# Another order of matmuls into the same PSUM banks: low-weight products with the second half first, scores by query part instead of by key group

## The diff under test

In the MLP the two matmuls with the low part of the weights now take the second half first. Together with the order of the four before them, three matmuls in a row write the bank of the second half, and the last one and the first two of the next product write that of the first half. In the scores the loops are exchanged: the high queries go through the three groups of keys, then the low queries through them in reverse; the order within the very first tile, where keys arrive in parts, stays. The number of matmuls, their operands and the place of every wait stay as they are.

```diff
--- before.py
+++ after.py
@@ -663,15 +663,20 @@
                 if dst is ps_s and not first:
                     pe.wait_ge(s_free.sem, s_free.more())
                 heads = ((0, FULL), (1, FULL)) if TILES[k] is None else (TILES[k],)
-                for gi in range(NG):
-                    if apart:
+                if apart:
+                    for gi in range(NG):
                         pe.wait_ge(first_split.sem, first_split.more())
+                        for q, first_q in ((qt_hi, True), (qt_lo, False)):
+                            done = mm(dst[:, gi], q[:, 0, 0:P], kt[:, 0, gi * SC:(gi + 1) * SC],
+                                      start=first_q, stop=not first_q)
+                else:
                     for par, t in heads:
-                        keys = kt[:, par, gi * SC:(gi + 1) * SC]
                         cols = slice(t * P, (t + 1) * P)
-                        end = par == heads[-1][0]
-                        mm(dst[:, gi], qt_hi[:, par, cols], keys, start=par == heads[0][0], stop=False)
-                        done = mm(dst[:, gi], qt_lo[:, par, cols], keys, start=False, stop=end)
+                        for q, groups in ((qt_hi, range(NG)), (qt_lo, reversed(range(NG)))):
+                            for gi in groups:
+                                done = mm(dst[:, gi], q[:, par, cols], kt[:, par, gi * SC:(gi + 1) * SC],
+                                          start=par == heads[0][0] and q is qt_hi,
+                                          stop=par == heads[-1][0] and q is qt_lo)
                 done.then_inc(s_full.sem, 1)
 
             def transposes(k, freed=None):
@@ -749,7 +754,7 @@
                         for half in range(2):
                             mm(dst[:, half], wh, x_h[:, half], start=start, stop=False)
                             mm(dst[:, half], wh, x_l[:, half], start=False, stop=False)
-                        for half in range(2):
+                        for half in (1, 0):
                             done = mm(dst[:, half], wl, x_h[:, half], start=False, stop=stop)
                     if sem is not None:
                         done.then_inc(sem.sem, 1)
```

## What the kernel has to compute

```python
def _attn_ref(q, k, v):
    q_pool = q.reshape(B, H, S // 2, 2, D).mean(axis=3)
    scores = np.matmul(q_pool, k.transpose(0, 1, 3, 2)) / np.sqrt(D)
    attn = np.exp(scores - np.max(scores, axis=-1, keepdims=True))
    attn = attn / (np.sum(attn, axis=-1, keepdims=True) + 1e-09)
    return np.matmul(attn, v)

def _moe_ref(x, w_in, w_out):
    h = x @ w_in
    return (np.maximum(h, 0.0) + np.log1p(np.exp(-np.abs(h)))) @ w_out

def _moe2_ref(x, w_gate, w_val, w_out, rms_g):
    xn = x / np.sqrt(np.mean(x * x, axis=-1, keepdims=True) + 1e-06) * rms_g
    g = xn @ w_gate
    return (g / (1.0 + np.exp(-g)) * (xn @ w_val)) @ w_out
```

## Baseline

| | before |
|---|---|
| time, median of 3 runs | 702.7 us (702.35 to 703.5) |
| the profiled execution: time / span | 702.08 us / 700.0 us |
| TensorE matmuls (PE): busy, count | 684.3 us (98%), 5056 |
| TensorE weight loads (PEld): busy, count | 672.0 us (96%), 5056 |
| VectorE / ScalarE / GpSimd busy | 56% / 53% / 50% |
| granted TensorE clock | 1.00 |
| share of the chain that ended last: lines 753 / 751 / 750 | 20% / 20% / 20% |
| the same: lines 673 / 674 (scores) | 5% / 5% |

### Profiler output for the unedited kernel

One profiled execution on the slowest core, in us unless ns is written; L12 is line 12 of the kernel. 1 busy time (PEld: TensorE's weight loads), 2 busy tenths in 40 slices (PEclk: granted clock), 3 DMA queues, 4 the chain that ended last, 5 costly groups with the idle time before them and its releaser, 6 DMA issues.

```text
span 700.0 us, 12405 instructions
## 1 busy us (share of the span) xinstructions
PE 684.3 (98%) x5056; PEld 672.0 (96%) x5056; DVE 389.2 (56%) x572; ACT 370.8 (53%) x620; POOL 348.9 (50%) x370
## 2 busy tenths in 40 slices
PE   7999999999999999999999999999999999999998
PEld 6988998999999989999999999999999999999997
DVE  4989999999989874342127545203442315545401
ACT  4877887888788884553234333323553324433320
POOL 5787776766777422444334434443444342534440
PEclk9999999999999999999999999999999999999999
DMA  7427426071533121322222232324222231322221
GB/s 172 121 51 169 101 70 162 9 170 37 134 90 81 61 61 46 91 76 90 86 83 63 89 91 77 91 90 143 91 76 90 76 91 46 106 91 78 89 62 67
DMA packets 28920, 62.47 MB, mean 89 GB/s; under 512 B 3776, under 2 KB 4416, under 8 KB 28864
## 3 DMA queue, kind: packets, MB, share of 16 engines
q1 hardware_dynamic: 27344, 58.96, 31.0%
q10 hardware_dynamic: 1520, 2.72, 1.2%
HBM read 59.31 MB, written 2.36 MB: 88 GB/s over the span
## 4 chain that ended last, share of the span: by engine, by line
PE 86%; DVE 6%; POOL 3%; ACT 2%; DMA 1%; issue 1%; SPq 0%; POOLq 0%; DVEq 0%
PE ps L753 20%; PE ps L751 20%; PE ps L750 20%; PE ps L696 8%; PE ps L683 7%; PE ps L673 5%; PE ps L674 5%; DVE prob L495 3%; PE ps L706 1%; POOL kt L289 1%; DVE big_lo L502 1%; DMA q_raw<-in_qT 1%; DVE o_t L525 1%; DMA k_raw<-in_kT 1%; POOL q_sum L271 1%
## 5 line engine op out<-in xcount | busy, mean ns | idle before, releaser
L328 POOL TENSOR_TENSOR w_lo<-k_raw,w_hi 128x512 fp32r<-128x512 f32 x136 | 177.9, 1309 | 269.4 <-ACT w_hi L346 269.1
L750 PE MATMUL ps<-xt_hi,w_hi 128*128 128x288 f32 x640 | 178.3, 293 | 0.7 <-DVE o_t L531 0.7
L751 PE MATMUL ps<-xt_lo,w_hi 128*128 128x288 f32 x640 | 177.9, 294 | 0.0
L753 PE MATMUL ps<-xt_hi,w_lo 128*128 128x288 f32 x640 | 137.0, 295 | 0.0
L346 ACT CAST w_hi<-k_raw 128x512 fp32r<-128x512 f32 x136 | 83.5, 614 | 96.9 <-PE ps L753 93.9
L751 PE MATMUL ps<-big_lo,w_hi 128*128 128x288 f32 x448 | 124.5, 294 | 0.0
L750 PE MATMUL ps<-big_hi,w_hi 128*128 128x288 f32 x448 | 124.3, 292 | 0.0
L750 PEld LDWEIGHTS ps<-xt_hi,w_hi 128*128 128x128 f32 x640 | 120.2, 188 | 0.9 <-issue 0.8
L751 PEld LDWEIGHTS ps<-xt_lo,w_hi 128*128 128x128 f32 x640 | 120.2, 188 | 0.1
L495 DVE TENSOR_SCALAR_CACHE_REDUCE prob<-ps 128x1152 f32<-128x1152 f32 x72 | 97.5, 1354 | 19.8 <-PE ps L674 16.6
L352 ACT CAST big_hi<-ps 128x512 fp32r<-128x512 f32 (+1 forms) x144 | 88.5, 641 | 28.4 <-PE ps L683 26.9
(11 more groups left out here) (69 smaller groups left out, 896.1 us busy)
## 6 DMA issues: line engine op xcount, KB each, us to landing
k_raw<-in_w_stream SPq DMA_DIRECT2D x136, 256.0 KB, 2.5
k_raw<-in_kT SPq DMA_DIRECT2D x31, 288.0 KB, 4.5
q_raw<-in_qT SPq DMA_DIRECT2D x30, 288.0 KB, 5.9
v_raw<-in_v SPq DMA_DIRECT2D x16, 288.0 KB, 6.5
out_x<-prob ACTq DMA_DIRECT2D x8, 288.0 KB, 2.3
q_raw<-in_qT SPq DMA_DIRECT2D x2, 224.0 KB, 5.0
k_raw<-in_kT ACTq DMA_DIRECT2D x1, 288.0 KB, 3.7
q_raw<-in_qT SPq DMA_DIRECT2D x2, 64.0 KB, 3.9
```

Source lines behind the costliest of these rows:

```text
L328: g.tensor_tensor(w_lo[:, s, :], w_raw[:, s, :], w_hi[:, s, :].bitcast(F32), ALU.subtract).then_inc(w_ready.sem, 1)
L750: mm(dst[:, half], wh, x_h[:, half], start=start, stop=False)
L751: mm(dst[:, half], wh, x_l[:, half], start=False, stop=False)
L753: done = mm(dst[:, half], wl, x_h[:, half], start=False, stop=stop)
```

## On the chip

Slower: a run takes 0.78% more time than it did.

The kernel with the change takes 707.81 us (707.55 to 709.03) against 703.1 us before (702.35 to 703.84): the ratio is 1.0078, with a 95% interval of 1.0064 to 1.0091, so it is slower: the medians of the four runs each are 4.7 us apart, the ratio stands for 5.5 us. The prediction had 702.5 us, at most 703.9 us.

The account below looks back on a forecast made before the run. The prediction took TensorE to set the time where the change acts, without a gap in the MLP and nearly throughout in the attention. Changes of bank had no price, so the terms summed to 0 us; forecast 702.5 us, range 700.2 to 703.9.

Parts of the forecast that it names:

- TensorE sets the time in the MLP: MLP: matmuls follow each other without a gap, a product of six every 0.79 us, about 131.7 ns each.
- no matmul, weight load or wait comes or goes: Whole change: it removes no matmul, column or wait, and a longer run of equal weights need not remove a load.
- consumers stay where they are: Whole change: the completion of each group and its consumers move nowhere.
- the scores are neutral: Attention scores: about 180 more changes of bank, at no price seen.
- One reading of the scores: Scores of a tile: the six matmuls stand 0.17 to 0.18 us apart.
- the price of the new order: MLP and scores: the order changes only how often the next matmul writes another PSUM bank; put at 0 us.
- a change of bank has no price: MLP: the step to the same bank takes 0.13 us, the three after it 0.39 us, so no price is seen.
- The sum of 0 us: MLP and scores together: changes of bank show no price, so the change brings 0 us.
- The prediction's rival: MLP: 720 fewer changes of bank save 2.7 us, giving 700.0 us; chance of faster 0.27.
- 3.8 ns for each change of bank: Last 50 us: low-weight line 31.7% of the chain against 30.8% at line 750, 0.45 us over some 118 matmuls each.
- some 900 changes of bank fewer: MLP: changes of bank fall from four to two per product where the same bank pair goes on, counted over 544 products.

## Review

### Why the prediction was wrong

The moving data of a product are 576 columns of 4 bytes, read in two halves of 288; half 1 is the second. The main cause of the measured outcome: reading half 1 before half 0 in the two low-weight matmuls makes each product of six matmuls take 800 instead of 790 ns, in all eight stages of the MLPs; 544 products times 10 ns are 5.4 us; from the first to the last product the MLPs take 5.3 us longer, and the profiled spans differ by 5.5 us. With that exchange alone the kernel took 707.78 us, a ratio to before of 1.0084 (1.0066 to 1.0103); with the reordered scores alone 702.36 us, a ratio of 1.0004 (0.9992 to 1.0016).

- Right: that TensorE sets the time in the MLP, that no matmul, weight load or wait comes or goes (5056 matmuls and as many loads in both), that consumers stay where they are, and that the scores are neutral. One reading of the scores was loose and bears on nothing: of the five steps between the six score matmuls of a tile, the first takes a median of 235 ns before and 238 ns after, only the others 0.17 to 0.18 us.
- The step that failed is the price of the new order: the prediction took the changes of bank for all that the order changes, read from a few steps of some 0.13 us in the timeline before that a change of bank has no price, and put 0 us. That a change of bank has no price held; that nothing else about the order has one did not: it costs 10 ns per product, less than 2 ns per matmul (131.7 to 133.3), and 544 products make 5.4 us of it. The steps that were read are rounded to 10 ns, and all of them are steps of the old order. Finer steps would have pointed the wrong way: to the nanosecond the two steps before that stay in a half, and so in a bank, take about 131 and 129 ns, the four others 131.5 to 134 ns, as if fewer changes saved time, while after the change all six lie between 132 and 135 ns. The rounding alone left room for some microseconds on both sides (5.4 us, if a product is off by 10 ns); the upper end of the range, 1.4 us above the forecast, left that out. The sum of 0 us stands on 702.7 us before, so that it gives 702.7 us; the forecast was 702.5 us, without a reason for the difference.
- The prediction's rival, that fewer changes of bank save time, had the wrong quantity and the wrong sign. It took the PSUM bank for what the order changes, and 3.8 ns for each change of bank from the shares of the chain. When the two low-weight matmuls read the halves in the order of before but wrote the banks in the order of after, a product took 790 ns; with the reads of after and the banks of before it took 800 ns. What the prediction counted, some 900 changes of bank fewer in the MLPs, cost and saved nothing that these runs show.
- What it did not consider is the address of what is read. Half 1 begins 1152 bytes after half 0, 128 bytes past a multiple of 256. With half 1 read from 1024 bytes after half 0, a multiple of 256, the two orders took the same 790.0 ns; with 1088 bytes, 64 past such a multiple, the same 793 ns; with 896 bytes, again 128 past, 790 and 800 ns as with 1152. The score groups begin 1536 bytes apart, a multiple of 256, which agrees with their indifference; that they would mind another distance was not tried.
- That this is a matter of start addresses and of their sequence is shown, at the four distances tried. By what mechanism the sequence costs time is open: neither the weights' order (another one with the same halves: 790 ns) nor a clock (1.00 granted in the stages read) explains it, and the times fit no rule that adds a fixed price per change of half: with two changes in a product it took 800 ns, with four 790, and with strict alternation, six, 800 again. Nor do order and address settle it alone: right behind a stretch at 800 ns, without an interruption, the order of before took 806.7 ns. That 1024 bytes is also a multiple of 512 leaves open which of these distances is the one that counts.

The Trainium skill, page "TensorE: Matmul & The Clock Gate", section "Back-to-back issue gap", says that in a stream of weight loads and matmuls the spacing is set by both, and gives N / 2.4 + 2.5 ns for a matmul by itself; for 288 columns that is an estimate of 122.5 ns. This case's traces measure 131.7 ns before and 133.3 ns after, so the spacing is above the estimate in both, and by the measurement it also depends on where the halves begin and in which order they are read.

### What to carry to other kernels

Where one engine is busy without a gap, measure the period of the repeated group over many repeats, not single steps of a rounded timeline: 10 ns in 790 ns was the whole 0.8% here. Steps of the old order, however fine, give no price for a new one: it had to be run. Before reordering matmuls, look at the start addresses of the moving operands; halves that begin 896 or 1152 bytes apart (odd multiples of 128) made the order matter, halves that begin 1024 bytes apart did not, and the PSUM banks did not either. Change one of two coupled things at a time: with the order of reads and the order of banks turned separately, one kernel run told them apart.

### What the runs showed of the hardware that was not expected

- A stream of equal matmuls can hold one of two rates and keep it: the order of before took 790.0 ns per product in all of its own kernel, and 806.7 ns, 2.1% more, in the last stage of a kernel where it followed on an 800 ns order without an interruption. With the reads of before and the banks exchanged, products of about 807 ns went over to 790 ns after the stream had been interrupted at 370.6 us, by a pause of some 0.3 us and four other matmuls. Not every order is held so: one that reads the halves as 0 1 1 0 0 1 took 790 ns right behind a stretch at 800 ns.
- The bank of PSUM that a matmul writes, and whether the one before it wrote the same, had no price here: five changes of bank in a product took 800 ns, one took 800 ns, three took 790 or 800 ns, according to the reads.
